# Chunked delta-rule attention: float32 output product, work moved between engines, a longer and unrolled pipeline

## The chip, the cores and the metric

One core of a Trainium2 chip runs the whole program. The metric is the device time of one execution in microseconds. A core has five engines with an instruction queue each: PE (TensorE) for matrix products, DVE (VectorE), ACT (ScalarE) and POOL (GpSimd) for elementwise work, SP (SyncE) for starting DMAs. An engine takes its instructions strictly in the order of its queue; one that waits for a semaphore holds all behind it.

## The reference

The inputs are q, k, v of shape 4 x 8 x 768 x 48 (batch, head, token, head dimension) and beta of shape 4 x 8 x 768. The first stage is a recurrence over tokens; two dense layers follow.

```python
k_n = k / (norm(k) + 1e-6)
for t in range(768):
    y[:, :, t] = q_t @ state                     # state: 48 x 48 for each batch and head
    state += beta_t * outer(k_t, v_t - k_t @ state)
x = y as (4, 768, 384)
theta = x @ w_theta; z = (x cos theta, x sin theta); u = x + w_tok_r @ zr + w_tok_i @ zi
x = u + relu(u @ w_ch)
out = x + relu(layernorm(x) * g @ w_ch1) @ w_ch2
```

## The kernel before

The recurrence (stage A) is done in chunks of 128 tokens, all 8 heads at once: 24 chunks, 6 for each batch. A chunk goes through four phases.

1. Scale. POOL squares k (`squares`), DVE sums and finds the largest q (`sums`), ACT takes the root, DVE inverts (`norm`), POOL scales k and q (`scaled`). ACT and POOL then write k and q as float16 high and low parts into `nat` (`natural_hi`, `natural_lo`).
2. Prep. PE transposes `nat` (`transposes`, `transpose_q`) and ACT copies the results to `stk` (`stack`). Four Gram products of 4 heads follow (`gram`): k with k for two halves of the heads, then k with q. DVE multiplies each by a mask (`masked`), ACT rounds it to float16 (`a_hi`), POOL takes the remainder (`a_lo`). DVE builds the first 2 x 2 block step of an inverse in `trit` (`tt1`, two operations), PE transposes it (`t1_transpose`), ACT copies it (`t1`).
3. Levels. Six doublings of a triangular inverse. Level lv: `level_z` on PE, `z_evict` on DVE, then `level_t` and `level_tt` on PE, evicted by DVE (`t_evict` for levels 0, 1, 3) or ACT (levels 2 and 4, and every `tt_evict`). The next level's `level_z` needs the `t_evict` of this one. The sixth level has no `level_t`.
4. Solve. `from_state`, `right_side`, `right_hi`, `first_solution`, `u1`, `residual`, `residual_of`, `correction`, `solution`, `times_beta`, `ub_high`, `ub_low`, `new_state`, `state_sum`, `state_hi`, `state_lo`: a serial chain that passes PE, DVE, ACT and POOL in turn and carries the state to the next chunk. `outputs` on PE forms y out of the masked k-q products and u times beta, as three float16 products for each head; `y_out` on ACT scales it with a factor that `y_scale` on DVE made.

Slot g of the program runs solve of chunk g, levels of chunk g + 1, prep of g + 2, scale of g + 3. Each engine's order inside a slot is written out by hand in its function `emit`. The helper `slots` (L387) writes slots -3 to 1 out, then puts slots 2 to 19 into a hardware loop of three rounds of six slots, then writes slots 20 to 22 out. The solve of chunk 23 is mixed into the start of stage B (from L839 on PE: `x_transposed`, `theta`, `mix`), which comes behind a wait of all five engines for `a_done`. Stage B and the last dense layers (matrix products in float32r of 384 columns, L829 to L831) fill the rest of the time; the change leaves their order as it is, but for `y_scale` and `scaled_v` of chunk 23, which leave their start.

The lines that are used below: L594, L601 transposes; L617, L618 `gram`; L627 `t1_transpose`; L647 `level_z`; L662, L664 `level_t`; L674, L676 `level_tt`; L690, L691 `from_state`; L700 `first_solution`; L729 `new_state`; L743 to L745 `outputs`; L753 the only full float32 product, in `largest_v`; DVE L1051 `masked`, L1057 and L1060 `tt1`, L1067 `z_evict`, L1073 `t_evict`, L1082 `right_side`, L1107 `y_scale`, L1124 `theta_weights_lo`; ACT L1419 every rounding copy, L1456 `y_out`; POOL L1729 `beta_masks`, L1737 `scaled`, L1745 and L1748 `natural_lo`, L1767 `a_lo`, L1762 `state_lo`.

## Time and profile before

| what | value |
|---|---|
| median of 3 runs | 1053.11 us (1050.71 to 1053.56) |
| profiled execution, own time | 1051.96 us |
| its span | 1050.1 us, mean granted clock 0.974 |
| PE, busy in the span | 899.1 us (86%) |
| DVE | 652.6 us (62%) |
| POOL | 546.8 us (52%) |
| ACT | 515.9 us (49%) |
| first and last store of y before stage B | issued at 71.48 us and shortly before 452 us |
| stage A, 300 to 400 us, busy | PE 81.66, DVE 89.33, ACT 82.42, POOL 86.74 us |

Busy shares over the span mix two stages. Behind 480 us PE alone is full, in 40 slices mostly 9 tenths; ahead of 450 us all four engines are between 6 and 9 tenths, and no one of them is full. Durations overlap: an elementwise operation is recorded longer than the step to the next one behind it by about 0.08 us, and a group of 8 products of PE ends some 0.16 us after its last one was issued. The rows are in the section below.

### The profile page before, as it was taken

To read this page: it belongs to the slowest core of one execution; us is meant where nothing else is said; L and a number is where in the kernel's file an instruction comes from. 1 tells how busy PE (TensorE), PEld (TensorE's weight loads), DVE (VectorE), ACT (ScalarE), POOL (GpSimd) and SP (SyncE) were. 2 spreads that over 40 slices of the span, in tenths; PEclk is the share of its full clock that TensorE was granted. 3 is DMA by queue.
4 is the path that set the end of the run, shared out by engine and by line. 5 is a ranking of instruction groups with operands and counts; after the bars stand their busy time and mean duration, and the time that the engine had idled before them with its cause. 6 is when DMAs were issued, how large, how long until landed. Compare 5 with 4: busy or idle time off the path is not lost.

```text
span 1050.1 us, 27624 instructions
## 1 busy us (share of the span) xinstructions
PE 899.1 (86%) x10771; PEld 836.3 (80%) x10771; DVE 652.6 (62%) x1013; ACT 515.9 (49%) x889; POOL 546.8 (52%) x484
## 2 busy tenths in 40 slices
PE   2688878787878787768979899798999999999998
PEld 1577767676767676658979889798899999999998
DVE  6788889788978897779581753815433333333331
ACT  3578888688868887656341331404422322322320
POOL 4679898789878989455452422513222222222210
PEclk9789999899999999989999999999999999999999
DMA  8011211121212113023101020025010110110100
GB/s 293 2 41 33 63 41 56 35 63 34 62 35 63 38 58 115 9 87 111 46 35 57 7 82 0 30 83 176 34 39 16 37 39 15 34 41 15 35 19 23
DMA packets 36908, 55.13 MB, mean 52 GB/s; under 512 B 6464, under 2 KB 33344, under 8 KB 36800
## 3 DMA queue, kind: packets, MB, share of 16 engines
q1 hardware_dynamic: 36800, 53.59, 15.9%
q8 instruction: 80, 1.31, 0.5%
q14 instruction: 28, 0.23, 0.1%
HBM read 39.42 MB, written 14.16 MB: 51 GB/s over the span
## 4 chain that ended last, share of the span: by engine, by line
PE 37%; POOL 22%; issue 21%; DVE 15%; ACT 3%; POOLq 1%; DVEq 0%; DMA 0%; SPq 0%; ACTq 0%
PE bank L829 11%; PE bank L830 11%; PE bank L831 11%; POOL alo L1767 6%; POOL nat L1745 3%; POOL beta_mask L1729 3%; DVE r L1242 3%; POOL nat L1748 2%; POOL vs_t L1754 2%; DVE turns L1238 2%; POOL ksq L1724 1%; POOL ub_t L1774 1%; DVE z L1250 1%; DVE r L1240 1%; DVE turns L1236 1%
## 5 line engine op out<-in xcount | busy, mean ns | idle before, releaser
L1679 ACT ACTIVATE h_hi<-bank 128x384 fp32r<-128x384 f32 x96 | 47.3, 492 | 148.8 <-PE bank L831 148.7
L1067 DVE TENSOR_TENSOR zt<-bank,const 128x512 f16<-128x512 f32 x144 | 98.8, 686 | 30.9 <-PE bank L647 29.6
L1767 POOL TENSOR_TENSOR alo<-wfull,ahi 128x512 f16<-128x512 f32 x96 | 111.4, 1163 | 4.3 <-ACT ahi L1419 4.3
L1368 DVE SCALAR_TENSOR_TENSOR h_lo<-bank,h_hi 128x384 fp32r<-128x384 f32 x96 | 53.2, 557 | 93.6 <-ACT h_hi L1679 93.6
L829 PE MATMUL bank<-xn_hi,w_hi 128*128 128x384 f32 x288 | 96.3, 335 | 4.0 <-issue 2.6
L829 PE MATMUL bank<-wtok,z 128*128 128x384 f32 x288 | 97.5, 338 | 2.5 <-DVE z L1250 1.5
L831 PE MATMUL bank<-wtok,z 128*128 128x384 f32 x288 | 96.7, 336 | 0.0
L830 PE MATMUL bank<-wtok,z 128*128 128x384 f32 x288 | 96.6, 336 | 0.0
L831 PE MATMUL bank<-h_hi,w_lo 128*128 128x384 f32 x288 | 96.3, 334 | 0.0
L829 PE MATMUL bank<-h_hi,w_hi 128*128 128x384 f32 x288 | 96.3, 334 | 0.0
L830 PE MATMUL bank<-h_lo,w_hi 128*128 128x384 f32 x288 | 96.3, 334 | 0.0
L831 PE MATMUL bank<-xn_hi,w_lo 128*128 128x384 f32 x288 | 96.2, 334 | 0.0
L830 PE MATMUL bank<-xn_lo,w_hi 128*128 128x384 f32 x288 | 96.2, 334 | 0.0
L1419 ACT ACTIVATE trit<-bank 128x512 f16<-128x512 f32 x144 | 85.6, 595 | 21.3 <-PE bank L676 18.1
L1419 ACT ACTIVATE stk<-bank 128x1024 f16<-128x1024 f16 x72 | 73.7, 1023 | 16.8 <-PE bank L594 12.9
L1834 POOL TENSOR_TENSOR zf<-sincos,xn 128x768 f32<-128x768 f32 x24 | 45.1, 1879 | 61.4 <-ACT sincos L1565 61.4
L1376 DVE TENSOR_TENSOR o_t<-bank,x 128x384 f32<-128x384 f32 x24 | 13.4, 558 | 96.1 <-PE bank L831 96.1
L647 PE MATMUL bank<-tri,ahi 128*128 128x64 f16 x1152 | 60.3, 196 | 14.0 <-issue 7.5
L676 PEld LDWEIGHTS bank<-trit,zt 128*128 128x128 f16 x1152 | 54.7, 99 | 19.2 <-issue 2.6
L1419 ACT ACTIVATE tri<-bank 128x512 f16<-128x512 f32 (+1 forms) x72 | 53.0, 736 | 31.6 <-PE bank L627 25.4
L1073 DVE TENSOR_TENSOR tri<-bank,tri 128x512 f16<-128x512 f32 x72 | 49.3, 685 | 30.4 <-PE bank L664 30.3
L1840 POOL TENSOR_TENSOR ut_lo<-ut,ut_hi 128x384 fp32r<-128x384 f32 x24 | 25.4, 1066 | 74.0 <-ACT ut_hi L1419 74.0
(173 smaller groups left out, 2847.8 us busy)
## 6 DMA issues: line engine op xcount, KB each, us to landing
kq<-k_tokens SPq DMA_DIRECT2D x24, 192.0 KB, 2.5
kq<-q_tokens SPq DMA_DIRECT2D x24, 192.0 KB, 2.6
vall<-v_tokens SPq DMA_DIRECT2D x4, 1152.0 KB, 12.0
vraw<-v_tokens SPq DMA_DIRECT2D x24, 192.0 KB, 2.8
x_attention<-y_t SPq DMA_DIRECT2D x24, 192.0 KB, 1.9
xn<-x_attention SPq DMA_DIRECT2D x4, 1152.0 KB, 5.9
x_second<-ut SPq DMA_DIRECT2D x24, 192.0 KB, 1.9
x<-x_second SPq DMA_DIRECT2D x8, 576.0 KB, 4.1
```

Of the source, the lines that this page charges most:

```text
L647: x = mm(dst[:, h], ahi[i][:, 0, h, :], src[:, h], start=(h == 0), stop=(h == H - 1))
L676: x = mm(dst[:, h], zt[lv][:, h, :], src[:, h], start=False, stop=(h == H - 1))
L829: mm(dst, ah, bh, start=(start and k == 0), stop=False)
L830: mm(dst, ah, bl, start=False, stop=False)
L831: x = mm(dst, al, bh, start=False, stop=(stop and k == len(pairs) - 1))
L1067: v.tensor_tensor(first_half(zt[lv], lv), compact(bank_z, lv), mask, ALU.mult).then_inc(z_sb, 1)
L1073: v.tensor_tensor(t, compact(bank_t, lv), t, ALU.add).then_inc(t_sb, 1)
L1368: v.scalar_tensor_tensor(h_lo[:, f, :], banks[2 + f % 3][:, 0:TB], 0.0, h_hi[:, f, :].bitcast(F32), ALU.max, ALU.subtract).then_inc(hlo_ok, 1)
L1419: a_.activation(dst, src, ACT.Copy, scale=scale).then_inc(signal, 1)
L1679: a_.activation(h_hi[:, f, :], banks[2 + f % 3][:, 0:TB], ACT.Relu).then_inc(hhi_ok, 1)
L1767: g_.tensor_tensor(alo[o % RING][part], wfull[u % 2][:, :, :], ahi[o % RING][part], ALU.subtract)\
L1834: g_.tensor_tensor(zf[s % 2][:, :, :], sincos[s % 2][:, :, :], xn[:, s, :].unsqueeze(1).to_broadcast([P, 2, HD]), ALU.mult).then_inc(zf_ok, 1)
```

## The change

Five things are done at once, all in stage A.

- Float32 outputs: the masked k-q products stay float32 in a new buffer `wq` (ring of 3), and `outputs` is one float32 product for each head with `ub_t`, in place of three float16 ones. `a_hi` and `a_lo` of the two k-q halves go.
- Five-part k and q: `nat` holds five parts of 64 columns for each head in one row of 320 (k high, k low, k high again; q high, q low), so that `transposes` reads overlapping windows of it, and `natural_lo` is one operation of 768 elements in place of three of 384. The k-q transposes are copied by DVE (`stack_q`) and no more by ACT.
- The output scale `y_scale` is made by ACT in place of DVE.
- The pair step `tt1` is split: ACT writes the even columns of `trit` (`tt1_even`), POOL the odd ones in two operations of 512 elements (`tt1_pairs`, `tt1`). DVE has no part in it.
- There is no hardware loop: slots -5 to 22 are written out. Scale is done five chunks ahead (`squares`, `sums`, `norm` for g + 5, `scaled` and `natural_hi` for g + 4), `natural_lo` and prep three, levels 0 to 4 two, level 5 one. Solve up to `ub_low` is done for chunk g + 1, `new_state` and `outputs` for chunk g. So there are two more slots ahead of the first output. All beta come by one DMA. On SP, loads of later chunks stand ahead of the store of y in each slot. The `emit` of each engine has a new order.

The diff, cut to its core (the removed orders stand in the functions above):

```diff
+    K_PARTS = (0, 64)
+    Q_PARTS = 192
+    NAT = 320
...
-            ahi[i] = sba(f"ahi{i}", [P, 2, H, P], F16)
-            alo[i] = sba(f"alo{i}", [P, 2, H, P], F16)
+            ahi[i] = sba(f"ahi{i}", [P, H, P], F16)
+            alo[i] = sba(f"alo{i}", [P, H, P], F16)
+            wq[i] = sba(f"wq{i}", [P, H, P], F32)
...
+        FIRST, LAST = -5, STEPS - 1
...
+            for g in range(FIRST, LAST):
+                if g == LAST - 3:
+                    stage_b1_inputs()
+                if g + 5 >= 0 and g + 5 + RING < STEPS:
+                    load_kq(g + 5 + RING)
+                if g + 2 >= 0 and g + 2 + RING < STEPS:
+                    load_v(g + 2 + RING)
+                if g >= 0:
+                    store_y(g)
...
-                wait(pe, ahi_ok, b, 4 * NCH, 4 * c + 4)
-                wait(pe, alo_ok, b, 4 * NCH, 4 * c + 4)
+                wait(pe, w_ok, b, 4 * NCH, 4 * c + 4)
+                wait(pe, ub_ok, b, NCH, c + 1)
                 if c == 0:
                     wait(pe, y_ok, b, NCH, c)
-                if c == NCH - 1:
-                    wait(pe, ubhi_ok, b, NCH, c + 1)
-                    wait(pe, ublo_ok, b, NCH, c + 1)
                 for h in range(H):
-                    mm(head(bank_y, h), ahi[i][:, 1, h, :], head(ub_hi, h), start=(c == 0 and h == 0), stop=False)
-                    mm(head(bank_y, h), ahi[i][:, 1, h, :], head(ub_lo, h), start=False, stop=False)
-                    x = mm(head(bank_y, h), alo[i][:, 1, h, :], head(ub_hi, h), start=False, stop=(h == H - 1))
+                    x = mm(head(bank_y, h), wq[i][:, h, :], head(ub_t, h), start=(c == 0 and h == 0), stop=(h == H - 1))
                 x.then_inc(y_mm, 1)
...
+            def emit(g):
+                do(level_z, g + 1, 5)
+                solve(new_state, g)
+                do(level_z, g + 2, 0)
+                do(transposes, g + 3, 1)
+                do(level_tt, g + 1, 5)
+                do(transposes, g + 3, 0)
+                do(level_t, g + 2, 0)
+                do(level_tt, g + 2, 0)
+                solve(from_state, g + 1, 0, bank_r[0])
+                do(level_z, g + 2, 1)
+                solve(outputs, g)
+                do(level_t, g + 2, 1)
+                solve(first_solution, g + 1)
+                do(transpose_q, g + 3)
+                do(level_tt, g + 2, 1)
+                do(level_z, g + 2, 2)
+                solve(residual, g + 1)
+                do(gram, g + 3, 0)
+                do(level_t, g + 2, 2)
+                solve(correction, g + 1)
+                do(gram, g + 3, 1)
+                do(level_tt, g + 2, 2)
+                do(level_z, g + 2, 3)
+                do(gram, g + 3, 3)
+                do(level_t, g + 2, 3)
+                do(level_tt, g + 2, 3)
+                do(level_z, g + 2, 4)
+                do(gram, g + 3, 2)
+                solve(from_state, g + 1, 2, bank_y)
+                do(level_t, g + 2, 4)
+                do(level_tt, g + 2, 4)
+                do(t1_transpose, g + 3)
...
+            def stack_q(b, o):
+                wait(dve, tr_mm[2], b, NCH, o + 1)
+                v.tensor_copy(stk[o % RING][:, 2, :, :].rearrange("p h t -> p (h t)"), bank_tr[0][:, :].bitcast(F16))\
+                    .then_inc(stk_sb[2], 1)
...
+                if u < 2:
+                    wait(dve, alo_ok, b, 2 * NCH, 2 * o + u - 1)
+                    v.tensor_tensor(wk[u][:, :, :], ps, beta_mask[:, 4 * u:4 * u + 4, :], ALU.mult).then_inc(w_ok, 1)
+                else:
+                    wait(dve, y_mm, b, NCH, o - RING + 1)
+                    v.tensor_tensor(wq[o % RING][:, 4 * (u - 2):4 * (u - 1), :], ps, over_heads(upper, 4), ALU.mult)\
+                        .then_inc(w_ok, 1)
...
-            def y_scale(b, c):
-                wait(dve, y_ok, b, NCH, c)
-                v.tensor_tensor(fy[:, :], norms[c % NCH][:, H:H + 1], vmax[:, 2:3], ALU.mult)\
-                    .then_inc(fy_ok, 1)
...
+                do(z_evict, g + 1, 5)
+                solve(state_sum, g)
+                do(z_evict, g + 2, 0)
+                do(t_evict, g + 2, 0)
+                do(sums, g + 5)
+                solve(right_side, g + 1)
+                do(z_evict, g + 2, 1)
+                do(t_evict, g + 2, 1)
+                do(stack_q, g + 3)
+                do(z_evict, g + 2, 2)
+                solve(residual_of, g + 1)
+                do(masked, g + 3, 0)
+                solve(solution, g + 1)
+                do(masked, g + 3, 1)
+                do(z_evict, g + 2, 3)
+                do(t_evict, g + 2, 3)
+                do(largest_q, g + 5)
+                do(z_evict, g + 2, 4)
+                do(masked, g + 3, 2)
+                do(norm, g + 5)
+                do(masked, g + 3, 3)
...
+            def tt1_even(b, o):
+                wait(act, u2_mm, b, NCH, o - RING + 1)
+                even = trit[o % RING][:, :, :].rearrange("p h (k two) -> p h k two", two=2)[:, :, :, 0]
+                cast(even, over_heads(ident16[:, 0::2], H), even_ok)
...
+            def y_scale(b, c):
+                wait(act, y_ok, b, NCH, c)
+                wait(act, norm_ok, b, 3 * NCH, 3 * c + 2)
+                if b == 0 and c == 0:
+                    act.wait_ge(vscale, 3)
+                a_.activation(fy[:, :], norms[c % NCH][:, H:H + 1], ACT.Copy, scale=vmax[:, 2:3]).then_inc(fy_ok, 1)
...
+                do(y_scale, g)
+                do(t1, g + 2)
+                do(tt_evict, g + 1, 4)
+                solve(state_hi, g)
+                do(tt_evict, g + 1, 5)
+                do(stack, g + 3, 0)
+                do(square_root, g + 5)
+                do(tt_evict, g + 2, 0)
+                solve(right_hi, g + 1)
+                do(stack, g + 3, 1)
+                solve(u1, g + 1)
+                solve(y_out, g)
+                do(tt_evict, g + 2, 1)
+                do(t_evict, g + 2, 2)
+                do(a_hi, g + 3, 0)
+                do(tt_evict, g + 2, 2)
+                do(a_hi, g + 3, 1)
+                solve(ub_high, g + 1)
+                do(tt1_even, g + 3)
+                do(tt_evict, g + 2, 3)
+                do(natural_hi, g + 4)
+                do(second_hi, g + 4)
+                do(t_evict, g + 2, 4)
...
-                for a in (0, 2):
-                    lo = g_.tensor_tensor(nat[i][:, a, :, 64:64 + D], knq[:, a // 2, :, :], nat[i][:, a, :, 0:D],
-                                          ALU.subtract)
-                lo.then_inc(nat_lo, 1)
-                g_.tensor_tensor(nat[i][:, 1, :, 0:D], knq[:, 0, :, :], nat[i][:, 0, :, 0:D], ALU.subtract)\
-                    .then_inc(nat_lo, 1)
+                wait(pool, nat_hi, b, NCH, o + 1)
+                parts = nat[o % NCH][:, :, :].rearrange("p h (five w) -> p h five w", five=5)
+                g_.tensor_tensor(parts[:, :, 1:5:3, 0:D], knq[:, :, :, :].rearrange("p a h d -> p h a d"),
+                                 parts[:, :, 0:4:3, 0:D], ALU.subtract).then_inc(nat_lo, 1)
...
+            def tt1_pairs(b, o):
+                wait(pool, ahi_ok, b, 2 * NCH, 2 * o + 2)
+                g_.tensor_tensor(odd_columns(trit[o % RING]), odd_columns(ahi[o % RING]),
+                                 over_heads(tt1_mask16[:, 1::2], H), ALU.mult).then_inc(pair_ok, 1)
+            def tt1(b, o):
+                odd = odd_columns(trit[o % RING])
+                wait(pool, pair_ok, b, NCH, o + 1)
+                g_.tensor_tensor(odd, odd, over_heads(ident16[:, 1::2], H), ALU.add).then_inc(tt1_ok, 1)
...
+                do(natural_lo, g + 3)
+                do(squares, g + 5)
+                solve(state_lo, g)
+                do(scaled_v, g + 1)
+                do(a_lo, g + 2, 0)
+                do(a_lo, g + 2, 1)
+                do(beta_masks, g + 3)
+                do(scaled, g + 4)
+                solve(times_beta, g + 1)
+                do(tt1_pairs, g + 3)
+                do(tt1, g + 3)
+                solve(ub_low, g + 1)
```

On PE, the steady slot before, from `level_t` of level 0 (first row) over `level_z` of level 1 (L647) and `first_solution` (L700) to the start of `residual` (L708); L45 rows are register and semaphore work:

```order
L664 MATMUL bank3<-zt0,trit0 128x64 x8
L674 MATMUL bank4<-trit0,ident16 128x512
L676 MATMUL bank4<-trit0,zt0 128x64 x8
L594 MATMUL bank1<-ident16,nat4 128x128 x8
L45 ISA
L647 MATMUL bank2<-tri0,ahi0 128x64 x8
L45 REGISTER_ALU
L700 MATMUL bank6<-r16,trit2 128x48 x8
L45 REGISTER_ALU
L664 MATMUL bank3<-zt1,trit0 128x64 x8
L674 MATMUL bank4<-trit0,ident16 128x512
L676 MATMUL bank4<-trit0,zt1 128x64 x8
```

The same engine in the changed kernel, from `level_z` of level 1 (L646) over the float32 `outputs` (L742), `level_t` of level 1 (L664), `first_solution` (L702), the q transposes (L597) and `level_tt` (L676, L678) to `level_z` of level 2 and `residual` (L710):

```order
L646 MATMUL bank2<-tri2,ahi2 128x64 x8
L742 MATMUL bank7<-ub_t,wq0 128x48 x8
L664 MATMUL bank3<-zt1,trit2 128x64 x8
L702 MATMUL bank6<-r16,trit1 128x48 x8
L597 MATMUL bank0<-ident16,nat3 128x128 x8
L676 MATMUL bank4<-trit2,ident16 128x512
L678 MATMUL bank4<-trit2,zt1 128x64 x8
L646 MATMUL bank2<-tri2,ahi2 128x64 x8
L710 MATMUL bank5<-u1_16,ident4096 128x384
```

`outputs`, which stood near the end of the slot, now stands between level 1's `level_z` and `level_t`; the k transposes that stood between level 0 and level 1 are gone from here to the slot's start.

On POOL, the middle of the steady slot before, from `scaled` (L1737) over `times_beta` (L1774), `a_lo` (L1767) and `ub_low` (L1780) to `natural_lo`:

```order
L1737 TENSOR_TENSOR knq<-kq,rnorms 128x768
L45 REGISTER_ALU
L1774 TENSOR_TENSOR ub_t<-u_t,beta 128x384
L45 REGISTER_ALU
L1767 TENSOR_TENSOR alo<-wfull,ahi 128x512
L1780 TENSOR_TENSOR ub_lo<-ub_t,ub_hi 128x384
L45 REGISTER_ALU
L1767 TENSOR_TENSOR alo<-wfull,ahi 128x512
L45 REGISTER_ALU
L1745 TENSOR_TENSOR nat<-knq,nat 128x8x48 x2
L1748 TENSOR_TENSOR nat<-knq,nat 128x8x48
L45 REGISTER_ALU
```

POOL in the changed kernel, from `scaled` (L1681) over `times_beta` (L1728), the pair step (L1715, L1721), `ub_low` (L1734), `natural_lo` (L1688) and `squares` (L1667) to `state_lo` (L1704) and `scaled_v` (L1696):

```order
L1681 TENSOR_TENSOR knq<-kq0,rnorms 128x768
L1728 TENSOR_TENSOR ub_t<-u_t,beta 128x384
L1715 TENSOR_TENSOR trit2<-ahi2,tt1_mask16 128x512
L1721 TENSOR_TENSOR trit2<-trit2,ident16 128x512
L1734 TENSOR_TENSOR ub_lo<-ub_t,ub_hi 128x384
L1688 TENSOR_TENSOR nat0<-knq,nat0 128x8x2x48
L1667 TENSOR_TENSOR ksq<-kq2 128x384
L1704 TENSOR_TENSOR s_lo<-state,s_hi 64x384
L1696 TENSOR_TENSOR vs_t<-vraw1,vmax 128x384
```

Between u times beta and its low part there are now the two operations of the pair step where one remainder stood, and `natural_lo` and `squares` stand between that low part and the state's.

## Rows read from the trace of the kernel before

**Rows 1.** DMA queue of SP: the stores of y (start us, us, line).

```profile
71.48 0.34 SPq L490 DMA_DIRECT2D x_attention<-y_t  x1
...
189.49 0.36 SPq L490 DMA_DIRECT2D x_attention<-y_t  x1
211.36 0.35 SPq L490 DMA_DIRECT2D x_attention<-y_t  x1
...
416.02 35.85 SPq L490 DMA_DIRECT2D x_attention<-y_t  x3
```

**Rows 2.** Timeline, PE: the first instruction of stage B.

```profile
452.09 0.55 PE L839 MATMUL bank<-const,xn 128*128 128x128 f32 x3 [2.50 <-SPq L503]
```

**Rows 3.** Waits, 100 to 400 us: total, times, longest.

```profile
PE bank L627 <- DVE trit L1060: 20.9, 18, 1.5
POOL knq L1737 <- DVE rnorms L1042: 20.0, 17, 5.6
```

**Rows 4.** Timeline, PE: level 3 and 4, the transpose of the pair step.

```profile
129.44 0.41 PE L647 MATMUL bank<-tri,ahi 128*128 128x64 f16 x8
130.63 0.41 PE L664 MATMUL bank<-zt,trit 128*128 128x64 f16 x8
...
131.82 0.41 PE L647 MATMUL bank<-tri,ahi 128*128 128x64 f16 x8
...
135.62 0.62 PE L627 MATMUL bank<-ident,trit 128*128 128x128 f16 x8 [1.11 <-DVE trit L1060]
```

**Rows 5.** Groups by line, 100 to 400 us: busy us, mean ns, idle before.

```profile
L1767 POOL TENSOR_TENSOR alo<-wfull,ahi 128x512 f16<-128x512 f32 x70 | 80.9, 1158 | 0.0
...
L1745 POOL TENSOR_TENSOR nat<-knq,nat 128x384 f16<-128x384 f32 x36 | 44.3, 1251 | 3.2 <-ACT nat L1419 3.2
...
L1060 DVE TENSOR_TENSOR trit<-trit,ident 128x1024 f16<-128x1024 f16 x18 | 23.1, 1285 | 0.6
...
L1748 POOL TENSOR_TENSOR nat<-knq,nat 128x384 f16<-128x384 f32 x18 | 16.5, 915 | 0.0
```

**Rows 6.** Timeline, DVE: `y_scale` beside a busy POOL, then `tt1` and `y_scale` unhindered.

```profile
137.11 1.16 DVE L1107 TENSOR_TENSOR fy<-norms,vmax 128x1 f32<-128x1 f32 x1
...
411.66 0.69 DVE L1060 TENSOR_TENSOR trit<-trit,ident 128x1024 f16<-128x1024 f16 x1
...
413.93 0.15 DVE L1107 TENSOR_TENSOR fy<-norms,vmax 128x1 f32<-128x1 f32 x1
```

**Rows 7.** Timeline, DVE and ACT: an eviction, the copy behind that transpose.

```profile
129.88 0.69 DVE L1067 TENSOR_TENSOR zt<-bank,const 128x512 f16<-128x512 f32 x1 [0.29 <-PE bank L647]
...
136.27 1.02 ACT L1419 ACTIVATE tri<-bank 128x1024 f16<-128x1024 f16 x1 [1.06 <-PE bank L627]
```

**Rows 8.** Timeline, PE: float32 products of 128 columns, and the full float32 product.

```profile
50.12 0.38 PE L753 MATMUL bank<-vmax,one_row 1*128 1x1 f32 x2 [0.37 <-DVE vmax L1204]
...
460.10 0.53 PE L839 MATMUL bank<-const,xn 128*128 128x128 f32 x3
460.47 0.19 PE L690 MATMUL bank<-s_hi,stk 128*128 128x48 f16 x1
460.50 0.18 PE L691 MATMUL bank<-s_lo,stk 128*128 128x48 f16 x1
```

**Rows 9.** Timeline, DVE: a copy out of a bank.

```profile
455.23 0.56 DVE L1228 COPY xt<-bank 128x384 f32<-128x384 f32 x1 [0.53 <-PE bank L839]
```

**Rows 10.** Busy time by window: window, length, PE, PEld, DVE, ACT, POOL busy (instructions), PE clock, DMA share, GB/s.

```profile
300.00:400.00 100.00, 81.66 (x1891) 69.55 (x1890) 89.33 (x149) 82.42 (x143) 86.74 (x80) 1.00 0.14 43
```

**Rows 11.** Timeline, ACT and PE: the first chunk.

```profile
12.39 1.26 ACT L1419 ACTIVATE nat<-knq 128x768 f16<-128x768 f32 x2 [2.15 <-POOL knq L1737]
...
16.52 1.87 PE L594 MATMUL bank<-ident,nat 128*128 128x128 f16 x16 [16.52 <-POOL nat L1748]
```

**Rows 12.** Timeline, DVE: the pads of nat, and the weights of stage B.

```profile
10.83 2.01 DVE L1113 MEMSET nat<- 128x384 uint32 x5
...
448.83 1.99 DVE L1124 TENSOR_TENSOR wch_lo<-xt,wch_hi 128x1152 fp32r<-128x1152 f32 x1
```

More of the change, by code:

```diff
@@ L263, in delta_mix_mlp @@
         sums_ok = sem("sums_ok")
+        maxq_ok = sem("maxq_ok")
         sqrt_ok = sem("sqrt_ok")
@@ L820, in _ @@
+            pe.wait_ge(consts16, 3)
+            for g in range(FIRST, LAST):
+                if g == -1:
+                    largest_v()
+                emit(g)
             last = (B - 1, NCH - 1)
@@ L1210, in before @@
                     dve.wait_ge(vscale, 3)
-            slots(dve, emit, before)
+            for g in range(FIRST, LAST):
+                before(g)
+                emit(g)
+                if g >= LAST - 2:
+                    theta_weights_lo(g - LAST + 2)
             last = (B - 1, NCH - 1)
@@ L1282, in _ @@
             reduce_angle(0, 0, 2)
-            y_scale(*last)
             z_low(0, 0, 0)
@@ L1534, in before, with emit @@
-            def before(g):
-                act.wait_ge(pads, 1 if g == -3 else ZEROS)
-            slots(act, emit, before)
+            def emit(g):
+                do(y_scale, g)
[21 more added lines that the diff above has]
+                do(t_evict, g + 2, 4)
@@ L1539, in _ @@
+            def before(g):
+                if g == -4:
+                    act.wait_ge(pads, 1)
+                if g == -3:
+                    act.wait_ge(pads, ZEROS)
+            for g in range(FIRST, LAST):
+                before(g)
+                emit(g)
+                if g >= LAST - 2:
+                    theta_weights_hi(g - LAST + 2)
+            y_scale(*divmod(LAST, NCH))
             last = (B - 1, NCH - 1)
@@ L1780, in ub_low, with emit @@
                 g_.tensor_tensor(ub_lo[:, :], ub_t[:, :], ub_hi[:, :], ALU.subtract).then_inc(ublo_ok, 1)
[L1782 to L1807 removed]
+            def emit(g):
+                do(natural_lo, g + 3)
[10 more added lines that the diff above has]
+                solve(ub_low, g + 1)
             def before(g):
[L1811 to L1813 removed]
+                if g == -4:
+                    pool.wait_ge(pads, 1)
+                if g == -3:
+                    pool.wait_ge(pads, ZEROS)
             pool.wait_ge(const_ld, 16)
[L1816 removed]
+            for g in range(FIRST, LAST):
+                before(g)
+                emit(g)
             last = (B - 1, NCH - 1)
```

416 lines of the change are left out of this document (104 added, 312 removed).

## The prediction

> **What bounds the kernel now.** Read first where the time of stage A goes: the stores of y give its pace. Between the first and the eighth store lie seven slots in 118.01 us, so a slot takes 16.86 us [rows 1]. The step from 189.49 to 211.36 us is 21.87 us, 5.0 more: there the hardware loop turns. It turns twice. The last store ahead of stage B is issued at 416.02 + 35.85 = 451.87 us, and stage B begins at 452.09 us [rows 1, 2]. From there on nothing that the change touches is on the path but a few operations of chunk 23, so I keep the remaining 598 us.
>
> Read next why a slot takes 16.86 us when no engine is full. The waits name two: PE's transpose of the pair step waits for `tt1` on DVE, 20.9 us in 18 slots; POOL waits for `norm`, 20.0 us in 17 slots (5.6 at most, at a turn of the loop, so under 1 in an ordinary slot) [rows 3]. The ring that sets the pace is the chain of levels: `level_z`, evict, `level_t`, evict, six times, then the next chunk's transpose, its copy, and level 0 again. A half-step of it (product, eviction, next product) is 1.19 us on PE: 129.44, 130.63, 131.82 us [rows 4].
>
> The groups show a second burden: of the two operations of `tt1` on DVE the second takes 1.29 us beside a busy POOL and 0.69 us with POOL waiting for ACT; `y_scale`, one element wide, 1.16 us against 0.15. POOL's `natural_lo` pays as well: 1.25 us for L1745 where its twin L1748 takes 0.92 [rows 5, 6]. The two engines hold each other up where DVE reads two operands from SBUF.
>
> **The change, part by part.** I build the new slot from the same ring, then count what stands in its way on each queue.
>
> Ring without obstacles: from `level_z` of level 0 to `level_t` of level 4 nine half-steps, 10.7 us; 0.2 more where ScalarE's level 2 begins with a 512-column product (eight products of 128 columns are recorded at 0.62 us with a tail of some 0.17, so 0.056 each, and 512 columns about 0.2, an estimate); two groups of PE, `level_t` and `level_tt` of level 4, each with such a product, 0.9; then transpose, copy and the way back to `level_z`: 0.65 (135.62 to 136.27), 1.02, 0.06. Sum 13.55 us [rows 4, 7].
>
> Obstacles on PE in the new order. (a) `outputs` stands between `level_z` and `level_t` of level 1. `level_t` is ready 1.19 us behind that `level_z`, plus 0.3 that the eviction waits on DVE (below); the group itself takes 0.24 (0.41 recorded less the tail), so 1.25 us are free. What the float32 product costs, no row shows at this size. The one full float32 product of the trace is recorded as two instructions for one call, and a float32 product of 128 columns with its own weights steps on by 0.37 / 3 = 0.12 us; float16 products of 48 columns step by about 0.025 (460.47 to 460.50) [rows 8]. From below: 16 instructions at twice that 0.025, 0.8 us, and none of it shows. From above: 8 products of four such steps, 4.0 us. I take two steps each, 16 x 0.127 = 2.0 us, since the record counts two, and since a full-width weight load is in each. It stands 0.8 us over its gap. The three products that go (24 instructions, 0.6 us) had stood where PE was waiting anyway. (b) Three groups of 0.45 us between level 0's two products, two behind level 1, two around level 2 and 3: 0.65 us beyond their gaps.
>
> Obstacles on DVE: the state's sum ahead of level 0's eviction 0.2, `sums` and `right_side` ahead of level 1's 0.3. `stack_q` moves 1024 float16 values out of a bank. Bounds: 0.69 us, the row for 1024 float16 values of `tt1` without POOL in the way [rows 6], and 1.2 us, at the pace of the float32 copy (384 values in 0.56 us; an eviction of 512 in 0.69, so 1.02 ns for each further value) [rows 7, 9]. I take 0.69, nearest in type and size; then level 2's eviction is not held. At 1.2 it is, by 0.4.
>
> Sum: 13.55 + 0.8 + 0.65 + 0.5 = 15.5 us. The Trainium skill (VectorE: DVE Perf Modes, The perf-mode tier table) says of a 16-bit copy out of PSUM that it may run at up to two values a cycle. By that rule the lower of the two bounds holds, and the slot stays at 15.5; by the float32 row it would be 15.9.
>
> Do the others fit under 15.5? POOL was busy 86.74 us of 100, 14.6 in a slot [rows 10]. It loses two remainders (2.3) and three `natural_lo` operations (2 x 1.25 + 0.92 = 3.4); it gains one of 768 elements (1.7: twice L1748 less one start, an estimate) and the pair step, two of 512 that I price as `a_lo`, 1.16 each [rows 5]. That leaves 12.9 us. DVE, at 15.1 a slot, loses `tt1` and `y_scale` (3.6), gains 0.7. ACT, at 13.9, loses more than it gains. PE, at 13.8 with the tails of its groups, gains 1.4: 15.2, just below. The pair step begins on POOL about 10.3 us into the slot, when ACT has rounded the second half, and the transpose wants it at 13.8: 1.2 us of slack. Behind it are `ub_low` and then `new_state`, `state_sum`, `state_hi`, `state_lo` (which also stands behind `natural_lo` and `squares` on POOL) and `from_state`. Walked through the queues from the slot's first level: `from_state` at 2.4 us, u times beta done at 10.0, the pair step at 12.6, `ub_low` (0.9, as L1748) at 13.5, `new_state` at 14.9, and the three steps of the state (0.55, 0.5 and 0.9 with 0.05 to 0.2 between them) at 17.4; the next `from_state` has its place at 15.5 + 2.4 = 17.9. It fits, by 0.5. Hidden at no cost: the loads, which on SP now stand ahead of the store of y and hold it until `scaled` of the next slot; that store is wanted only by `y_out` two slots later.
>
> Fill. `natural_hi` of chunk 0 ran at 12.39 us and the first transposes at 16.52 [rows 11]. On ACT it now stands behind `square_root` of chunk 1, whose sums stand behind all of DVE's pads (2.01 us for five tiles before, more for the wider ones, and then those of the other buffers) [rows 12]: about 17.5 us, and the transposes at 20.2. Of these 3.7 us some comes back, since prep finds its scale done. I put the first store at 74 us instead of 71.5.
>
> End. From there 22 x 15.5 = 341. Slot 22 has only `level_z`, `new_state`, `level_tt` and `outputs` in it, 4 us less: 411. Then the second weight split, about 1.15 us on ACT (1152 columns at the pace of its copy of 1024 [rows 7]) and up to 1.99 on DVE, now behind `y_out` instead of beside it [rows 12]: stage B begins at 414 instead of 452.09, 38 us earlier.
>
> Of the profiled execution's 1051.96 us, 38 less is 1014 us. The median of the runs before, 1053.11, is 1.1 us above it, which changes nothing here.
>
> **The rivals.**
> Cheap product: if the float32 instructions hide their loads as float16 ones do (0.8 us), the 0.8 goes: slot 14.7 to 14.9 us, time about 1014 - 22 x 0.7 = 999. For it: the float16 steps of 0.025 us. Against: the 0.12 us step of the float32 rows [rows 8].
>
> GpSimd's chain holds: strided operations on every second float16 column have no row here. At 1.9 us each instead of 1.16 they use up the slack of 1.2 and push the transpose and `ub_low` by some 0.3, and with them `new_state`, `state_lo` and `from_state`; with `natural_lo` at two full 1.25 the state's chain passes 16 us. Slot 16.3, time 1014 + 22 x 0.8 = 1032. For it: the state's chain passes POOL three times in a slot. Against: nothing on DVE holds POOL up any more.
>
> Slower than before: the float32 product as four full steps. 8 x 4 x 0.127 = 4.0 us, so `level_t` of level 1 is late by 2.8, the slot 17.5 us, and stage B begins at 74 + 22 x 17.5 - 4 + 3 = 458, 6 us later than now: time about 1058. It decides from a slot of 17.2 us, 3.7 us for the product. Against it stands the record of two instructions for one call [rows 8]. The Trainium skill (FP8 and Floating Point Precision, TensorE Precision Notes) gives true FP32 four passes through the array. If each pass costs what one of the float32 rows costs, this rival is the forecast; by the trace four passes in two instructions are as likely, with 48 moving columns hidden under each weight load.
>
> **How the numbers follow.** Forecast (slot 15.0 to 16.0, 1003 to 1026 us): 0.54. Cheap product or better: 0.17. GpSimd's chain: 0.17. Slower through the float32 product: 0.07. The other 0.05 is stalls that I see no row for, an unrolled program that is fed too slowly among them (slots 0, 1 and 20 to 22 were written out before and ran at the same pace, against it). About 0.3% (3 us) is what a measurement of this kernel can tell from no change. Faster 0.90, same 0.02, slower 0.08. The range, 8 in 10, from half of the cheap case to a little beyond GpSimd's chain: 995 to 1038.
>
> **What would show it.** Stores of y 15.5 us apart, none over 18; first one near 74 us; stage B's first transpose near 414. The eight products of `outputs` recorded as 16 with 2.0 us from first to last, and `level_t` of level 1 right behind them. `stack_q` near 0.7 us. POOL's pair operations near 1.16 us and L1688 near 1.7. No wait of PE for the pair step. The prediction is wrong if the step between stores is set by POOL or by `from_state` waiting for `state_lo`, or if `outputs` takes over 3 us or under 1.3.

## The result and the profile after

The changed kernel takes 1035.45 us (median of 4 runs, 1032.37 to 1036.68) against 1052.37 us of the kernel before beside it (1050.71 to 1053.56). The ratio is 0.984, 95% interval 0.981 to 0.986: faster by 17 us, 1.6%, where 38 us had been forecast. The time lies inside the range, and close to what the rival of GpSimd's chain gave (1032). The experiments show that this chain was nevertheless not the cause.

The profiled execution is the fastest of the four, 1032.37 us, with a span of 1030.6. Busy time of the engines in the stretch of [rows 10], in the same columns (window, length, PE, PEld, DVE, ACT, POOL busy, PE clock, DMA share, GB/s; PEld is PE's weight loads):

```profile
300.00:400.00 100.00, 89.26 (x1904) 77.97 (x1904) 77.36 (x134) 77.94 (x138) 82.91 (x72) 1.00 0.21 64
```

DVE fell from 89 to 77 and POOL from 87 to 83, with more slots done in the 100 us. PE rose from 82 to 89: it is now the fullest engine, and its queue must have few gaps for the slot to become shorter. The chain of work that ended last, followed back from the last instruction over the whole span, before and then after:

```profile
PE 37%; POOL 22%; issue 21%; DVE 15%; ACT 3%; POOLq 1%; DVEq 0%; DMA 0%; SPq 0%; ACTq 0%
PE 67%; DVE 22%; issue 7%; ACT 3%; DMA 0%; DVEq 0%; POOL 0%; SPq 0%; ACTq 0%; POOLq 0%
```

("issue" is time in which an engine waited for nothing that the profile shows.) Before, this chain ran over POOL for 22% of the span; after, POOL is no longer in it.

ACT's copy of y (`y_out`) marks the slots. The first and the last before stage B in the timeline of ACT, after:

```profile
74.55 0.57 ACT L1417 ACTIVATE y_t<-bank,fy 128x384 f32<-128x384 f32 x1
...
431.90 0.58 ACT L1417 ACTIVATE y_t<-bank,fy 128x384 f32<-128x384 f32 x1 [1.45 <-issue]
```

Between them lie 22 slots in 357.35 us. An ordinary slot takes 16.15 us, and not 15.5. The slots at the three batch starts take 17.22, 17.44 and 17.23, one behind the second of them 17.41, and the last two slots 15.65 and 13.50. The same operation of the kernel before starts at 70.87 and 450.92 us.

The timeline of PE after shows one turn of the ring of levels, from `level_z` (L646) of level 0 at 214.50 to the next at 230.65, and the first instruction of stage B:

```profile
212.85 0.40 PE L646 MATMUL bank<-tri,ahi 128*128 128x64 f16 x8
...
214.50 0.40 PE L646 MATMUL bank<-tri,ahi 128*128 128x64 f16 x8 [0.45 <-DVE zt L1041]
...
216.69 0.40 PE L664 MATMUL bank<-zt,trit 128*128 128x64 f16 x8 [0.44 <-ACT trit L1364]
...
218.13 1.96 PE L742 MATMUL bank<-ub_t,wq 128*128 128x48 f32 x16
219.92 0.40 PE L664 MATMUL bank<-zt,trit 128*128 128x64 f16 x8
...
228.54 0.61 PE L626 MATMUL bank<-ident,trit 128*128 128x128 f16 x8
...
230.65 0.40 PE L646 MATMUL bank<-tri,ahi 128*128 128x64 f16 x8 [0.46 <-DVE zt L1041]
...
435.03 0.90 PE L810 MATMUL bank<-const,xn 128*128 128x128 f32 x3 [3.22 <-DVEq L1160]
```

Three readings. First, `outputs` is 16 instructions in 1.96 us, and `level_t` of level 1 starts 1.79 us behind their start. Second, `level_t` of level 0 starts 2.19 us behind `level_z` (214.50 to 216.69) and waits 0.44 us for an eviction by ACT. Third, from the transpose of the pair step (L626) to the next level 0 it is 2.11 us (228.54 to 230.65), at whose end PE waits for DVE's eviction of level 5, `zt`, although the matrix for level 0 has been there for 0.4 us (the ACT row at 213.05 below ends at 214.07, and this `level_z` starts at 214.50): both levels use the one bank `bank_z`.

The two evictions that are waited for, in the timelines of ACT and DVE after, with what stood on POOL beside DVE:

```profile
213.05 1.02 ACT L1364 ACTIVATE tri<-bank 128x1024 f16<-128x1024 f16 x1
...
215.84 0.60 ACT L1364 ACTIVATE trit<-bank 128x512 f16<-128x512 f32 x1 [0.47 <-PE bank L678]
```

```profile
211.95 0.91 DVE L1013 TENSOR_SCALAR norms<-norms 128x8 f32<-128x8 f32 x1
...
213.68 0.68 DVE L1041 TENSOR_TENSOR zt<-bank,const 128x512 f16<-128x512 f32 x1
```

```profile
211.91 0.92 POOL L1734 TENSOR_TENSOR ub_lo<-ub_t,ub_hi 128x384 f16<-128x384 f32 x1
```

The row at 215.84 is `tt_evict` of level 5 of the chunk ahead. The row at 211.95 is the first operation of `norm`, eight values for each partition. It should take 0.16 us, as the operation right behind it does, and takes 0.91: it ends 0.03 us behind POOL's operation. With `masked` behind it, it puts the eviction of level 5 (`zt` at 213.68) late.

What is waited for between 120 and 400 us (total us, times, longest), after:

```profile
POOL ub_t L1728 <- DVE u_t L1067: 30.7, 17, 4.9
POOL trit L1715 <- ACT ahi L1364: 10.6, 17, 0.6
PE bank L646 <- DVE zt L1041: 9.7, 16, 1.3
PE bank L664 <- ACT trit L1364: 7.8, 17, 0.6
```

POOL waits 1.8 us in each slot for the solution u (30.7 / 17); the two waits of PE come in each slot as well. No row has PE waiting for the pair step: [rows 3] had 20.9 us of that.

Groups by line in the same stretch (busy us, mean ns, idle before), after:

```profile
L1688 POOL TENSOR_TENSOR nat<-knq,nat 128x768 f16<-128x768 f32 x17 | 28.1, 1651 | 0.0
...
L1721 POOL TENSOR_TENSOR trit<-trit,ident 128x512 f16<-128x512 f16 x17 | 21.9, 1288 | 1.3
L1715 POOL TENSOR_TENSOR trit<-ahi,tt_mask 128x512 f16<-128x512 f16 x17 | 21.8, 1281 | 10.6 <-ACT ahi L1364 10.6
...
L1013 DVE TENSOR_SCALAR norms<-norms 128x8 f32<-128x8 f32 x16 | 14.5, 908 | 0.0
...
L1021 DVE COPY stk<-bank 128x1024 f16<-128x1024 f16 x17 | 11.8, 692 | 0.5 <-PE bank L597 0.5
...
L1053 DVE COPY r_t<-vs_t 128x384 f32<-128x384 f32 x3 | 6.1, 2020 | 0.0
```

`stack_q` (L1021) is at 0.69 us, `natural_lo` at 1.65, the pair operations at 1.28 and 1.29. The copy `r_t<-vs_t`, which only a batch's first chunk has in place of `right_side`'s sum, takes 2.0 us.

### The profile page after: what moved, and what is told of

The parts are those of the page before. It is cut to its first block, busy times and chain, and to the rows that moved or that the text cites. A ratio compares the mean times of both kernels' runs of the same rounds, so it can differ in the third digit from the quotient of the medians.

```text
span 1030.6 us, 26048 instructions
## 1 busy us (share of the span) xinstructions
PE 917.1 (89%) x10579; PEld 859.8 (83%) x10579; DVE 612.6 (59%) x965; ACT 489.9 (48%) x865; POOL 515.2 (50%) x436
## 4 chain that ended last, share of the span: by engine, by line
PE 67%; DVE 22%; issue 7%; ACT 3%; DMA 0%; DVEq 0%; POOL 0%; SPq 0%; ACTq 0%; POOLq 0%
PE bank L800 15%; PE bank L802 14%; PE bank L801 14%; DVE zt L1041 3%; PE bank L742 3%; PE bank L664 3%; PE bank L646 3%; DVE r L1188 3%; DVE wq L1034 2%; DVE norms L1013 2%; DVE tri L1047 2%; PE bank L678 2%; PE bank L676 2%; DVE wk L1031 2%; PE bank L615 1%
## 5 line engine op out<-in xcount | busy, mean ns | idle before, releaser
L1041 DVE TENSOR_TENSOR zt<-bank,const 128x512 f16<-128x512 f32 x144 | 99.1, 688 | 10.7 <-PE bank L646 7.8
L646 PE MATMUL bank<-tri,ahi 128*128 128x64 f16 x1152 | 59.0, 195 | 23.2 <-DVE zt L1041 12.5
L678 PEld LDWEIGHTS bank<-trit,zt 128*128 128x128 f16 x1152 | 54.5, 99 | 18.4 <-issue 1.4
L646 PEld LDWEIGHTS bank<-tri,ahi 128*128 128x128 f16 x1152 | 44.4, 99 | 29.6 <-ACT tri L1364 15.3
L664 PEld LDWEIGHTS bank<-zt,trit 128*128 128x128 f16 x960 | 41.4, 100 | 33.1 <-DVE zt L1041 14.3
L664 PE MATMUL bank<-zt,trit 128*128 128x64 f16 x960 | 48.9, 194 | 19.0 <-ACT trit L1364 10.4
```

The lines of the kernel that those rows point to most:

```text
L646: x = mm(dst[:, h], ahi[i][:, h, :], src[:, h], start=(h == 0), stop=(h == H - 1))
L664: x = mm(dst[:, h], trit[i][:, h, :], src[:, h], start=(h == 0 and lv not in T_BY_SCALAR), stop=(h == H - 1))
L678: x = mm(dst[:, h], zt[lv][:, h, :], src[:, h], start=False, stop=(h == H - 1))
L1041: v.tensor_tensor(first_half(zt[lv], lv), compact(bank_z, lv), mask, ALU.mult).then_inc(z_sb, 1)
```

## The experiments

Theory A from here on: the slot is the ring of levels on PE, and the 0.65 us that the sum lacks are the two waits seen above, at the two ends of level 0. The rival: the state's chain through POOL sets the slot. All kernels below are the changed one with an edit, unless it is said otherwise. The kernel before, beside the first four, took 1049.53 us (7 runs), 1050.27 beside the next four and 1051.19 beside the last three.

**Without the wait for level 5's eviction.** `level_t` reads `trit` and writes `bank_t`. For levels 1 to 4 it must wait until the level before has rewritten `trit`; at level 0 the wait is for a buffer of another chunk, and only an accident of the common wait.

```diff
                     wait(pe, tt1_ok, b, NCH, o + 1)
-                wait(pe, tt_sb, b, 6 * NCH, 6 * o + lv)
+                else:
+                    wait(pe, tt_sb, b, 6 * NCH, 6 * o + lv)
```

> In the changed kernel a slot is 16.15 us against 15.5 foreseen. Theory A (two waits of the ring of levels were missed): level_t of level 0 is issued 2.19 us behind its level_z because it waits for tt_sb, the eviction of the previous chunk's last level_tt, though it doesn't read it. Without that wait it goes at 1.6 us; level_tt of level 0 still waits, so level_z of level 1 gains 0.3 to 0.35 us: slot 15.8, total about 1028. Theory B (the state's chain through POOL, with a pair step of 1.28 us each instead of 1.16, sets the slot): nothing changes, slot 16.15, total 1035.

Measured: 1021.46 us (1015.82 to 1023.39), ratio 0.971 (0.966 to 0.976); slot 15.70. The timeline of PE in this kernel, `level_z` and `level_t` of level 0:

```profile
212.28 0.40 PE L646 MATMUL bank<-tri,ahi 128*128 128x64 f16 x8 [0.45 <-DVE zt L1042]
...
213.86 0.40 PE L665 MATMUL bank<-zt,trit 128*128 128x64 f16 x8
```

The step is 1.58 us in place of 2.19, the wait is gone, and the slot falls by 0.45. Of the 0.61 us, 0.17 is lost at the next step, where `level_tt` of level 0 still waits (`level_t` of level 0 to `level_z` of level 1 is 1.36 us in place of 1.19). The rival, under which nothing would have changed, falls. Against the changed kernel the median is 14 us less, the profiled execution 11, and stage B begins 10.7 earlier, at 424.35 us. Not all of it is the wait: 22 x 0.45 is 9.9 us, the slots at batch starts lose about 5 more, for a reason that a later experiment shows, and a first output 2.3 us later takes some of it back.

**`norm` moved** behind level 0's eviction on DVE, where POOL's short operations stand beside it.

```diff
                 do(z_evict, g + 2, 0)
+                if g > FIRST + 1:
+                    do(norm, g + 4)
                 do(t_evict, g + 2, 0)
...
                 do(masked, g + 3, 2)
-                do(norm, g + 5)
                 do(masked, g + 3, 3)
+                if g == FIRST:
+                    do(norm, g + 5)
```

> norm stands behind z_evict of level 0 in the next slot, where DVE has 1.5 us free, instead of ahead of the last masked product. Theory A: the first tensor_scalar of norm takes 0.91 us instead of 0.16 because POOL holds it, which makes the eviction of level 5 late and with it level_z of level 0 by 0.37 us: slot 15.8, total about 1027. Theory B: no change, 1035.

Measured: 1033.59 us (1032.31 to 1035.61), ratio 0.984 (0.980 to 0.989), slot 16.07: a miss for theory A's number, and near the rival's. The timeline of PE in this kernel, and that of POOL:

```profile
213.70 0.61 PE L626 MATMUL bank<-ident,trit 128*128 128x128 f16 x8
...
215.43 0.41 PE L646 MATMUL bank<-tri,ahi 128*128 128x64 f16 x8
215.99 0.61 PE L590 MATMUL bank<-ident,nat 128*128 128x128 f16 x8
...
217.93 0.40 PE L664 MATMUL bank<-zt,trit 128*128 128x64 f16 x8 [0.44 <-ACT trit L1367]
```

```profile
214.09 1.65 POOL L1691 TENSOR_TENSOR nat<-knq,nat 128x768 f16<-128x768 f32 x1
```

The hold is gone and L626 to level 0 is 1.73 us, as expected. But level 0's `level_t` follows 2.50 us behind. The k transposes (L590), which stand between, start 0.56 us behind `level_z` and not 0.25 (214.50 to 214.75 in the changed kernel). They need `natural_lo` of POOL, which ends at 215.74, 0.25 us ahead of them. Behind them, in PE's order, stands level 5's `level_tt`, whose eviction `level_t` waits for. So a wait for POOL, hidden until now behind the hold of `norm`, takes back what moving `norm` gives. I read this from the rows; no kernel here takes that wait away alone.

**Both edits together.**

> Both edits (the wait of level_t of level 0 gone, norm moved). Theory A: they stand in different stretches of the same ring and add: slot 15.4 to 15.5, total about 1020, the pace that had been foreseen. Theory B: 1035.

Measured: 1026.9 us (1022.05 to 1030.72), ratio 0.976 (0.971 to 0.981), slot 15.65, which is 0.05 less than with the first edit alone and not the 0.2 to 0.3 expected: both theories miss. L626 to level 0 is 1.73 us, but the transposes again start 0.56 us behind `level_z` (213.41 to 213.97), 0.26 behind the end of `natural_lo`, and `level_t` follows at 1.90 us where it was 1.58 with the first edit alone. The time is longer than that of the first edit, since the six slots at batch starts take 16.8 to 17.9 here and 15.5 to 15.7 there. In the first edit's kernel the copy `r_t<-vs_t` takes 0.85 us, here 1.95. Behind the long copies the granted clock also fell: it was 0.72 between 150 and 162 us here, and 1.00 there.

**Half the output products.** `outputs` leaves out heads 3 to 6 in all chunks but the first of a batch.

```diff
-                for h in range(H):
+                for h in (range(H) if c == 0 else (0, 1, 2, 7)):
```

> outputs computes 4 of 8 heads except in the first chunk of a batch: the other heads' products are left out. It prices the float32 product on the ring. Theory A: level_t of level 1, now 2.05 us behind its level_z, comes at 1.5: slot 15.6, total about 1023. Theory B, and a product that is hidden: no change, 1035.

Measured: 1027.62 us in one run, slot 15.62 to 15.79. From `level_z` to `level_t` of level 1 it is 1.52 us in place of 2.05. Four heads less are 0.9 us of PE, and 0.4 to 0.5 of it show: the float32 product stands over its gap by about half a microsecond. The mechanism of that term of the sum is borne out; at 0.8 us it was sized too high. The time is 4 us above the expected one: the slots at batch starts take 17.1 to 18.5 us.

**The copy at a batch's start as a reduction over one element**, the same values by another instruction.

```diff
-                    v.tensor_copy(r_t[:, :], vs_t[:, :]).then_inc(r_ok, 1)
+                    v.tensor_reduce(r_t[:, :], vs_t[:, :].unsqueeze(2), AX.X, ALU.max).then_inc(r_ok, 1)
```

> The copy r_t<-vs_t of a batch's first chunk (2.11 us recorded where POOL is busy, 17.2 to 17.4 us slots at the three batch starts) is made by a tensor_reduce over one element, which reads SBUF by one port only. If the copy is held by POOL: 0.55 us, the three slots back to about 16.1, and the slow-clock stretch behind one of them gone: 1035.4 less 4 to 5, about 1031. If the long slots come from the missing state chain or the load order instead: no change.

Measured: 1030.61 us (1026.7 to 1034.78), ratio 0.983 (0.979 to 0.986), slot 16.14, and 16.2 at batch starts. The ratio alone does not tell this kernel from the changed one (0.984); the slots do, and stage B begins at 430.58 us, 4.5 earlier. The group of this instruction in this kernel first; then DVE and POOL of the changed kernel at the second batch's start:

```profile
L1053 DVE TENSOR_REDUCE r_t<-vs_t 128x384 f32<-128x384 f32 x3 | 1.6, 542 | 0.0
```

```profile
152.60 2.01 DVE L1053 COPY r_t<-vs_t 128x384 f32<-128x384 f32 x1
154.53 0.68 DVE L1041 TENSOR_TENSOR zt<-bank,const 128x512 f16<-128x512 f32 x1
```

```profile
150.27 2.27 POOL L1709 TENSOR_TENSOR alo<-wk,ahi 128x512 f16<-128x512 f32 x2
152.49 1.90 POOL L1672 TENSOR_TENSOR beta_mask<-beta,const 128x1024 f32<-128x1024 f32 x1
```

The copy is issued at 152.60, just behind the start of POOL's longest operation, and ends 0.22 us behind that one's end (154.39). `right_side` stands ahead of level 1's eviction, so the ring is held with it. In the first experiment the copy, issued at 152.65, came while `a_lo` had 0.63 us left, and ended 0.22 us behind that. The reduction is not held, and with it the slot of 17.41 us is gone too. The Trainium skill (VectorE: DVE Perf Modes, Mode 2×_2P) says that a copy or a `tensor_scalar` within SBUF can use both read ports of VectorE for its one tensor. The Trainium skill (GPSIMD Engine Reference, Key points) says that such operations contend with GpSimd. The rows agree: `tensor_scalar` 0.91 instead of 0.16 us, the copy 2.0 us where the reduction takes 0.54.

**Unrolling alone**, on the kernel before.

```diff
-            with eng.Fori(0, B - 1) as b:
+            for b in range(B - 1):
                 for c in range(2, NCH):
                     emit(b, c, True, True, True, True)
-                following = eng.snap(b + 1)
                 for c in range(2):
-                    emit(following, c, True, True, True, True)
+                    emit(b + 1, c, True, True, True, True)
```

> The kernel before with its hardware loop written out, nothing else. If the unrolling alone takes the two long slots away (21.9 and 20.9 us instead of 16.9): 9 us less than before, about 1043. If a written-out program is fed more slowly, or pays elsewhere: 1052 or more.

Measured: 1038.71 us (1038.02 to 1042.04), ratio 0.989 (0.986 to 0.991). The slots are 16.86 us, two in each batch 16.6, without the two long ones, and stage B begins at 441.73. So some 11 of the 17 us gained need nothing but the written-out loop. All other parts of the change together give about 6 us: the 0.71 us by which a slot is shorter is worth 15.6 over 22 slots, and the later first output (3.3), the batch starts (4.7 longer here, and shorter than the other slots there) and the longer way from the last `y_out` to stage B (2.0) take most of it back.

**The outputs in two pieces**: heads 0 to 2 behind `new_state`, ahead of level 0, and heads 3 to 7 at their place in level 1.

```diff
                 solve(new_state, g)
+                solve(outputs, g, 0)
                 do(level_z, g + 2, 0)
...
-                solve(outputs, g)
+                solve(outputs, g, 1)
```

> The changed kernel with outputs cut in two: heads 0 to 2 behind new_state, ahead of level_z of level 0, heads 3 to 7 where all stood. Theory A: the first part falls in PE's wait ahead of level_z of level 0 (0.45 us) and costs 0.2 there, the second is shorter by 0.68: slot 15.7, total about 1025. Theory B (state's chain): 1035.

Measured: 1021.18 us (1016.47 to 1022.62), ratio 0.972 (0.968 to 0.976), slot 15.70 as expected. From `level_z` to `level_t` of level 1 it is 1.52 us, as with half of the products, and L626 to level 0 grows from 2.10 to 2.17. The same work in two gaps is worth as much of a slot as the wait that the first experiment took away, and as much as leaving half of the products out.

**Four edits at once**: no wait for level 5, `norm` moved, the reduction, the split outputs.

> Edits of e1, e2, e5 and e7 together. Theory A: slot 14.9 to 15.1 (16.15 less 0.35, 0.37 and 0.45), total about 1007. If the state's chain through POOL is next in line at about 15.4 us: about 1014. Theory B: 1031.

Measured: 1004.59 us (1004.38 to 1008.25), ratio 0.958 (0.955 to 0.961): 46 us faster than the kernel before. The slot is 15.25, above theory A's 14.9 to 15.1 and below the 15.4 of the state's chain; stage B begins at 409.39. The timeline of PE in this kernel:

```profile
202.58 0.61 PE L626 MATMUL bank<-ident,trit 128*128 128x128 f16 x8
203.03 0.40 PE L646 MATMUL bank<-tri,ahi 128*128 128x64 f16 x8
203.26 0.21 PE L732 MATMUL bank<-ub_hi,nat 128*128 128x48 f16 x2
...
204.07 0.85 PE L744 MATMUL bank<-ub_t,wq 128*128 128x48 f32 x6
204.76 0.40 PE L646 MATMUL bank<-tri,ahi 128*128 128x64 f16 x8
...
206.34 0.40 PE L665 MATMUL bank<-zt,trit 128*128 128x64 f16 x8
...
207.93 1.29 PE L744 MATMUL bank<-ub_t,wq 128*128 128x48 f32 x10
209.21 0.41 PE L665 MATMUL bank<-zt,trit 128*128 128x64 f16 x8
```

No wait is left between L626 and level 0, but the way is 2.18 us long: level 5, `new_state` and three heads of `outputs` fill it. PE is busy 14.3 us of a slot (263.36 us of 280). The slots at two of the three batch starts take 15.9 us. There DVE and POOL show:

```profile
236.62 1.20 DVE L1018 TENSOR_SCALAR norms<-norms 128x8 f32<-128x8 f32 x1
```

```profile
236.63 2.27 POOL L1716 TENSOR_TENSOR alo<-wk,ahi 128x512 f16<-128x512 f32 x2
```

At its new place `norm` is held there by POOL: its two `tensor_scalar` take 0.84 and 1.20 us, the second as long as the first of POOL's two `a_lo` beside it, and level 0's `t_evict` stands behind it: `level_z` of level 1 follows `level_t` of level 0 by 2.02 us and not 1.36. Three more kernels ask which of the possible limits the 15.25 is.

**`norm` back at its old place** in that kernel.

> e8_all with `norm` at its old place, ahead of `masked` 3, so the three other edits remain. Theory A (the hold of `norm` by GpSimd was hidden in e2 only because level 0's wait for the eviction took it back; that wait is gone now): T1TR to the next level 0 goes back from 1.73 to 2.1 us, slot 15.25 -> 15.6, time 1012. Rival (the hold is worth the 0.08 us that e2 showed, another chain sets the slot): slot 15.3, time 1006.

Measured: 1007.72 us (1003.65 to 1009.76), ratio 0.958 (0.954 to 0.962), slot 15.25. The rival's outcome, but for another reason than it gave: L626 to level 0 is 2.18 us here too (204.99 to 207.17 us), and PE does not wait at its end. PE's own work now covers the hold of `norm`, so moving it is worth nothing in an ordinary slot. The long slots at batch starts are gone here (15.1 to 15.3), as `norm` no longer stands ahead of `t_evict`.

**A lighter pair step.** The second operation of the pair step in the kernel of the four edits, done for one head; the identity is missing for the other seven.

```diff
-                g_.tensor_tensor(odd, odd, over_heads(ident16[:, 1::2], H), ALU.add).then_inc(tt1_ok, 1)
+                g_.tensor_tensor(odd[:, 0:1, :], odd[:, 0:1, :], over_heads(ident16[:, 1::2], H)[:, 0:1, :], ALU.add).then_inc(tt1_ok, 1)
```

> e8_all with the second operation of the pair step on GpSimd done for one head of eight only; the identity is not added for the other seven. It frees about 1.1 us of GpSimd in a slot, ahead of `ub_low` and everything behind it. Theory A (what bounds e8_all is the ring of levels on TensorE with its evictions): slot stays at 15.25, time within 2 us of 1004.6. Rival (GpSimd's queue, through the remainder of the state and of u, or the transpose of the pair step bounds it): slot 14.9 or less, time 997 or less.

Measured: 1008.68 us (1008.02 to 1012.08), slot 15.25 (to 0.01). In this kernel POOL's queue and the state's chain do not set the slot. The time is 4 us more. Between the two profiled executions the difference is 4.7 us: 1.4 ahead of stage B, where among others the slots at batch starts take 16.05, with `norm` held as above, and 3.3 behind its start, where the edit changes nothing. From the start of stage B to the end the traces here have 593.2 to 598.5 us, whatever the edit, and why is not shown; so differences of a few us between these kernels' times are read from the slots.

**Fewer output products** in the kernel of the four edits: heads 3 to 6 left out of the second piece, but for a batch's first chunk.

> e8_all with the products of heads 3 to 6 left out of `outputs` in all chunks but the first of a batch. It takes 0.9 us of TensorE's work out of the gap between level 1's two products. Theory A (ring on TensorE): even split, the five products at the old place take 1.1 us, just the 1.19 us of the gap, so the gain is 0 to 0.15 us a slot: 15.1 to 15.25, time 1001 to 1004. Rival (TensorE is short of time as a whole, 14.4 of 15.25 us busy, so that what it saves shows in full): slot 14.4 to 14.6, time 990.

Measured: 1008.26 us (1005.18 to 1013.37), slot 15.25 again, the upper end of theory A's range. PE's sum of work is not the limit either. The timelines of PE and DVE in this kernel:

```profile
208.15 0.40 PE L646 MATMUL bank<-tri,ahi 128*128 128x64 f16 x8
208.38 0.40 PE L744 MATMUL bank<-ub_t,wq 128*128 128x48 f32 x2
209.66 0.41 PE L665 MATMUL bank<-zt,trit 128*128 128x64 f16 x8 [0.87 <-DVE zt L1045]
```

```profile
207.23 0.69 DVE L1051 TENSOR_TENSOR tri<-bank,tri 128x512 f16<-128x512 f32 x1
207.83 0.54 DVE L1004 TENSOR_REDUCE ksum<-ksq 128x8 f32<-128x384 f32 x1
208.44 0.56 DVE L1060 SCALAR_TENSOR_TENSOR r_t<-bank,vs_t 128x384 f32<-128x384 f32 x1
208.92 0.68 DVE L1045 TENSOR_TENSOR zt<-bank,const 128x512 f16<-128x512 f32 x1
```

From `level_z` to `level_t` of level 1 it is 1.51 us, as with the full products (207.70 to 209.21). There PE was busy all the time; here it waits 0.87 us for an eviction that stands on DVE behind `sums` and `right_side`. Two queues hold this step for equally long, so relieving one gives nothing. That the other long step, L626 to level 0, is held by PE's own three groups I read from the timeline; I have not tried it.

## Why the prediction was right and wrong

- *The frame* held for the changed kernel: the ring of levels sets the slot, no engine is full, the two loop turns go, stage B is as long as before within what the other traces vary (598.0 us before, 595.6 after). That the same ring set the slot of the kernel before was read from its waits and is not shown; the chain followed back from its end ran largely over POOL. The direction was right; the gain was 17 us where 38 were expected.
- *The slot*, 15.5 us: the step that failed; it is 16.15. The steps of the ring that I had walked, with `outputs` and the groups of PE, are together 0.33 us shorter than the sum had them. Two terms were missing. Level 0's `level_t` waits for the eviction of level 5 of the chunk ahead, 2.19 us in place of 1.59. And L626 to level 0 takes 2.11 in place of 1.73, for the eviction of `bank_z` by level 5. So -0.33 + 0.60 + 0.38 = 0.65 us, 14.3 us over 22 slots. In the kernel before, both products of level 5 stood ahead of level 0, at 136.07 and 137.25 us with level 0 at 137.71. In the new order its `level_tt` stands behind level 0's `level_z` (215.19 and 214.50 us), 1.5 us ahead of the `level_t` that waits for its eviction. The new order showed that; I had walked the ring of one chunk and not the waits that it shares with the chunk ahead. The first experiment shows the first term (0.45 of 0.60 in the slot). Of the second only 0.05 to 0.08 showed, with the first in the way and without it, since `natural_lo` of POOL holds the transposes 0.3 us longer once level 0 comes earlier. So the sum of 0.65 tells where the time stood, not what removing both waits gives: the slot without them is 15.65 and not 15.5.
- *The float32 product*, 2.0 us, 0.8 over its gap: 1.79 us measured from its start to the next group's, some 0.5 of it over the gap, as removing half showed. The cheap product and the slower rival, with four full steps, both fall.
- *`stack_q`* at 0.69 us: as taken, the lower of its two bounds.
- *GpSimd's chain* (rival, 1032): its time nearly came, which was luck, as its mechanism did not. The pair operations take 1.28 us and not 1.16, far from 1.9; POOL waits for u in every slot, and in the kernel of the four edits 1.1 us less work on it changed no ordinary slot. POOL does have a part in the loss by another way: it holds `norm` and the copy on DVE, and its `natural_lo` is the next thing that PE waits for.
- *Batch starts*: not foreseen. The sum took every slot as equal; four of them are 1.1 to 1.3 us longer, 4.7 in all, three with the copy of a batch start in them. That copy, 0.90 us before, is held to 2.0 by POOL's order. Nothing in the prediction asked what DVE's operations with one operand in SBUF meet; it had tied the mutual hold to two operands. The fourth, behind the second batch start, falls in a stretch with the granted clock at 0.86 (250 to 262 us; 0.50 between 254 and 256, which is 1.2 GHz, where eight transposes take 1.03 us in place of 0.61). PE had just waited 0.87 us for the eviction behind the held copy.
- *Fill*: the first `y_out` at 74.55 us against 74 (the forecast was of its store, which before was issued 0.6 us behind it). *End*: 3.13 us from the last `y_out` to stage B against 3; but the last two slots save 3.15 us and not 4.
- Sum of the misses for the start of stage B: 14.3 (slot) + 4.7 (long slots) + 0.85 (last slots) + 0.55 (first output) + 0.5 (small differences between slots) + 0.13 (end) = 21.0, which is 435.03 less 414.

## What to carry to other kernels

When chunks overlap, a ring is walked with every buffer that it shares with the chunk ahead (a bank, a count of evictions), since a new order can put that chunk's last use right ahead of this one's first. A wait in a helper that all levels share can be needless at one of them, and can still cost 0.45 us of every slot. Several limits of nearly equal length hide each other: judge an edit in the kernel where the others are already gone, as moving `norm` was worth 0.08 us a slot alone, and at the end nothing in an ordinary slot and 0.8 us more at a batch start.

## What the runs showed of the hardware

A `tensor_scalar` and a `tensor_copy` of DVE within SBUF ended 0.03 to 0.22 us behind the end of the operation that POOL was running when they were issued: an eight-element `tensor_scalar` took 0.91 us instead of 0.16, a copy of 384 float32 values 2.0 us where the same move as a `tensor_reduce`, which is not held, took 0.54. What it costs depends on how much POOL's current operation has left: the same copy took 0.85 us in the kernel of the first experiment.

A full float32 product of 128 x 128 by 48 columns is recorded as two instructions, and steps on by 1.79 / 16 = 0.112 us for each instruction, 0.22 for each head. POOL's operations on every second float16 column took 1.28 us for 512 values, against 1.16 for contiguous float32 into float16. A turn of the hardware loop cost 4 to 5 us in this pipeline of five engines (slots of 20.91 and 21.86 us among those of 16.86), and written out the long slots were gone.
